# Splitting a feature table earlier, a third fold buffer, turned rows ahead of the sums, and weights split three chunks ahead, in a five-stage fp32 kernel on one core

## The chip, the cores and the metric

The kernel runs on one core of a Trainium2 chip. That core has five engines that run their own instruction streams and meet only at semaphores: TensorE (PE, matrix products, writes to PSUM), VectorE (DVE), ScalarE (ACT), GpSimd (POOL) and SyncE (SP, which here only issues transfers). SBUF is the working memory and PSUM holds eight banks of matmul results. The metric is the device time of one execution in microseconds (us).

## The reference, cut to what matters

Three parts follow one another; the output of one is the input of the next.

```python
# part 1: attention with sinks and a sliding window (B=2, H=8, S=768, head 64)
scores = q @ k.T / 8, kept where key < 4 or 0 <= query - key < 128
x = softmax(scores) @ v                      # -> (2, 768, 512)
# part 2: mixing over tokens and over channels
theta = x @ w_theta
y = w_tok_r @ (x * cos(theta)) + w_tok_i @ (x * sin(theta))
u = x + y
x2 = u + max(u @ w_ch, 0)
# part 3: real part of a 2-D Fourier transform, then an MLP
mixed = real(fft(fft(x2, axis=1), axis=2))   # tokens, features
u2 = x2 + mixed
un = (u2 - mean(u2)) / sqrt(var(u2) + 1e-6)
out = u2 + max(un @ w_ch1, 0) @ w_ch2        # 512 -> 2048 -> 512
```

Everything is held to fp32. Each fp32 operand of a product is written as a rounded part (`hi`) and a rest (`lo`), and each product is three matmuls: hi*hi, hi*lo, lo*hi.

## The kernel before, in words

The order of every engine's work is written out by hand in one function per engine; nothing is scheduled automatically. An engine's stream is strictly in order, so an instruction that waits for a semaphore holds back everything behind it on that engine.

**The pair that splits.** For every weight chunk or table, SP loads it into one of two staging buffers (`stage`, later `stage_mlp`, which lie in the same bytes), ACT writes the `hi` part (`split_hi`), and DVE (`split_lo`) or, for the MLP, POOL (`split_mlp`, L326) writes the `lo` part. SP may load chunk c only when chunk c-2 has been split. The chunks in order: two of `w_theta`, six of `w_tok`, two of `w_ch`, one feature table `dft_d`, three token tables `dft_s`, sixteen MLP chunks (each 128 columns of `w_ch1` and 128 rows of `w_ch2`).

**Stages on PE.** After attention come twelve steps of token mixing. Then follows the list `ORDER`: `ch` is a quarter of the channel mixing (four tiles of 12 matmuls each, in two PSUM banks, so tile i needs that DVE has emptied tile i-2: `x2_done`, L951), `dft_d` is the feature transform of one batch (`features`), `dft_s` is one tile of the token transform (`tokens`). The order is ch 0, 1, 2, dft_d 0, ch 3, dft_s 0, 1, dft_d 1, dft_s 2, 3, 4, 5. Then comes the MLP: three passes `c` over 512 tokens, each with sixteen steps `f`: `up(c, f)` (12 matmuls) and, two steps behind, `down(c, f-2)` (12 matmuls).

**The fold.** The feature transform does not read x2 but its sums and differences of mirrored tokens. `fold(k)` on POOL writes them to one of two buffers `fold_f` (L628, L629), `round_fold(k)` on ACT writes `fold_hi` (L788), `rest_fold(k)` on DVE writes `fold_lo` (L1023) and frees the buffer; k is 0 to 3 for the first batch, 4 to 7 for the second. Each needs one tile of channel mixing. The feature table itself (`cd_hi`, `cd_lo`) is built by ACT and DVE (L768 to L777, and L312 and L332), and POOL sets one column of it to zero (L648, L649). POOL also adds `x_hi` and `x_lo` for each of the sixteen tiles (`sum_x`, L617).

**The token stage.** For each of the six tiles t, PE turns x2 (transposes) and multiplies; ACT copies the results out (`copy_parts`); POOL combines them (`mixed_rows`, L638 to L642); DVE adds x2 and writes `u2` and its row sums (`sum_rows`, L1033, L1054). `tokens(t)` on PE needs `sum_rows(t-2)`. In between, the first 512 tokens are prepared for the MLP: DVE normalises 128 rows (`normalise`, L1065, `un_f`), PE turns them (`turn_un`, L1314), ACT and DVE split them (`round_un` L832, `rest_un` L1073, `un_lo`). `turn_un(0, 3)` stands in front of `tokens(5)` on PE and needs `normalise(0, 3)`. ACT also computes squares of the rows for the variance (`square_rows`, L819).

**Weights of the MLP.** `AHEAD = 2`: chunks 0 and 1 are split while the last two token tiles run, and chunk f+2 in step f of pass 0, on ACT behind the activation of step f (L885), then on POOL. The turned rows of the second pass, `un_lo[1]`, lie in the bytes of the staging buffers, so `rest_un(1, 0)` on DVE waits until all sixteen chunks are split; it stands in step f = 12, and PE's `turn_un(1, 1)`, one step later, needs it.

## Time and profile before

| | |
|---|---|
| Runs | 607.72 us median of 3 (607.08 to 609.77) |
| Profiled execution | 610.25 us, span of the core 608.3 us, mean granted PE clock 0.976 |
| PE busy | 578.8 us, 95% of the span |
| DVE, ACT, POOL busy | 272.0, 208.6, 234.3 us (45%, 34%, 39%) |
| HBM | 53 GB/s over the span |
| Chain that ended last | PE 76%, DVE 10%, POOL 6%, issue 5%, ACT 2%, DMA 1% |

The profiled execution is one execution; the time of a run is its span and some 2 us around it. "Busy" counts a matmul up to its modelled end, so matmuls that follow each other closely overlap, and their rate is read from their starts. The granted clock is what the chip gave TensorE in a stretch: 1.00 is 2.4 GHz, 0.50 is 1.2 GHz. The chain is followed back from the last instruction to what released it. Stages on PE, read from its starts: attention to 97.8 us, token mixing to 232.8, channel mixing, feature and token transform to 327.6, MLP to 602.5, last sums and writes to 608.3.

### The profile page before, as it was taken

The numbers are of one execution on the slowest core, as the hardware profiler recorded it, in microseconds if no ns is written. First come the engines' busy times: TensorE is split into PE (matmuls) and PEld (weight loads), VectorE is DVE, ScalarE is ACT, GpSimd is POOL, SyncE is SP. The second block draws the span as 40 slices with busy tenths as digits, with TensorE's granted clock in tenths as the row PEclk, the third lists the DMA queues.
The fourth block names the chain that finished last, engine by engine and source line by source line (L and its number), as shares of the span: only waits on it lengthen the run. The fifth ranks groups of instructions, "written<-read, shape, count | busy, mean of one in ns | idle before, by whom it ended". The sixth has DMA issues, their size and how long they took to land.

```text
span 608.3 us, 8921 instructions
## 1 busy us (share of the span) xinstructions
PE 578.8 (95%) x3503; PEld 483.6 (79%) x3503; DVE 272.0 (45%) x564; ACT 208.6 (34%) x509; POOL 234.3 (39%) x253
## 2 busy tenths in 40 slices
PE   7989998999999999799988999969999999999997
PEld 4767777888888888699976888858888888888885
DVE  6999979867485536454543111212211123201112
ACT  5898954343143214223545333311111111101110
POOL 7899986443242325655346544430100000200000
PEclk8999998999999999989997999979999999999999
DMA  8999011300000020310002333300100000100001
GB/s 202 255 203 264 3 53 53 103 36 36 0 2 1 1 87 6 133 36 1 1 2 70 103 105 103 103 1 1 69 1 0 1 1 1 70 1 0 1 1 70
DMA packets 10058, 33.12 MB, mean 54 GB/s; under 512 B 1424, under 2 KB 2064, under 8 KB 10000
## 3 DMA queue, kind: packets, MB, share of 16 engines
q1 hardware_dynamic: 9216, 30.58, 17.8%
q0 software_dynamic: 480, 1.57, 0.7%
q8 instruction: 28, 0.46, 0.3%
q10 hardware_dynamic: 320, 0.39, 0.2%
q14 instruction: 14, 0.11, 0.1%
HBM read 29.39 MB, written 3.15 MB: 53 GB/s over the span
## 4 chain that ended last, share of the span: by engine, by line
PE 76%; DVE 10%; POOL 6%; issue 5%; ACT 2%; DMA 1%; ACTq 0%; DVEq 0%; POOLq 0%
PE banks L1135 74%; DVE e_sb L913 3%; DVE pt_own L941 2%; DVE pt_prev L942 1%; POOL x_lo L556 1%; POOL w_lo L326 1%; PE banks L1314 1%; POOL mixed L638 1%; DMA q_in<-qT 1%; POOL x_f L568 1%; DMA stage<-dft_s 1%; PE banks L1223 1%; POOL x L617 1%; POOL mixed L640 1%; ACT x_hi L760 0%
## 5 line engine op out<-in xcount | busy, mean ns | idle before, releaser
L1116 DVE SCALAR_TENSOR_TENSOR h_lo<-banks,h_hi 128x512 fp32r<-128x512 f32 x48 | 33.2, 691 | 202.1 <-ACT h_hi L885 202.1
L885 ACT ACTIVATE h_hi<-banks 128x512 fp32r<-128x512 f32 x48 | 28.7, 598 | 214.1 <-PE banks L1135 214.1
L1135 PE MATMUL banks<-un_hi,w_hi 128*128 128x512 f32 x192 | 76.5, 398 | 2.9 <-POOL w_lo L326 2.9
L1135 PE MATMUL banks<-w_hi,h_hi 128*128 128x512 f32 x192 | 76.4, 398 | 0.0
L1135 PE MATMUL banks<-un_lo,w_hi 128*128 128x512 f32 x192 | 76.2, 397 | 0.0
L1135 PE MATMUL banks<-un_hi,w_lo 128*128 128x512 f32 x192 | 75.8, 395 | 0.0
L1135 PE MATMUL banks<-w_lo,h_hi 128*128 128x512 f32 x192 | 75.4, 393 | 0.0
L1135 PE MATMUL banks<-w_hi,h_lo 128*128 128x512 f32 x192 | 75.3, 392 | 0.0
L326 POOL TENSOR_TENSOR w_lo<-stage_mlp,w_hi 128x512 fp32r<-128x512 f32 x32 | 40.7, 1293 | 39.2 <-ACT w_hi L312 39.2
L1135 PE MATMUL banks<-tok_hi,z_hi 128*128 128x512 f32 x192 | 51.0, 347 | 0.8 <-DVE z_lo L1002 0.8
L1135 PE MATMUL banks<-tok_lo,z_hi 128*128 128x512 f32 x192 | 50.7, 345 | 0.0
L1135 PE MATMUL banks<-tok_hi,z_lo 128*128 128x512 f32 x192 | 49.7, 340 | 0.0
L673 POOL DMA_INDIRECT out<-u,token_of x6 | 6.0, 999 | 111.4 <-DVE u L1128 110.5
L690 ACT ACTIVATE e_sb<-e_sb,negmax 128x260 f32<-128x260 f32 (+1 forms) x96 | 46.4, 486 | 4.8 <-DVE negmax L913 4.1
L1135 PEld LDWEIGHTS banks<-un_hi,w_hi 128*128 128x128 f32 x192 | 36.7, 191 | 11.2 <-POOL w_lo L326 3.3
L1135 PEld LDWEIGHTS banks<-un_hi,w_lo 128*128 128x128 f32 x192 | 36.8, 191 | 8.2
L1135 PEld LDWEIGHTS banks<-un_lo,w_hi 128*128 128x128 f32 x192 | 36.8, 191 | 7.8
L1135 PEld LDWEIGHTS banks<-w_hi,h_lo 128*128 128x128 f32 x192 | 36.3, 189 | 8.0
L1135 PEld LDWEIGHTS banks<-w_hi,h_hi 128*128 128x128 f32 x192 | 36.5, 190 | 7.5
L1135 PEld LDWEIGHTS banks<-w_lo,h_hi 128*128 128x128 f32 x192 | 36.5, 190 | 7.5
L1135 PE MATMUL banks<-k_in,q_in 64*128 64x260 f32 (+1 forms) x192 | 32.7, 424 | 5.2 <-DVE negmax L913 2.1
L913 DVE CUSTOM_DVE_ANT_0 e_sb<-banks,mask 128x260 f32<-128x260 f32 (+1 forms) x96 | 34.8, 400 | 4.8 <-PE banks L1135 4.7
(165 smaller groups left out, 1196.1 us busy)
## 6 DMA issues: line engine op xcount, KB each, us to landing
stage_mlp<-w SPq DMA_DIRECT2D x16, 512.0 KB, 3.3
v_sb<-v SPq DMA_DIRECT2D x8, 576.0 KB, 22.1
stage<-w_tok SPq DMA_DIRECT2D x6, 768.0 KB, 4.3
k_in<-kT SPq DMA_DIRECT2D x14, 198.0 KB, 15.3
q_in<-qT SPq DMA_DIRECT2D x14, 192.0 KB, 16.5
stage<-dft_s SPq DMA_DIRECT2D x3, 768.0 KB, 5.7
out<-u SPq DMA_DIRECT2D x5, 256.0 KB, 2.1
stage<-w_theta SPq DMA_DIRECT2D x2, 512.0 KB, 11.1
```

Of the source, the lines that this page charges most:

```text
L326: last = nc.gpsimd.tensor_tensor(lo, src, hi.bitcast(F32), ALU.subtract)
L556: nc.gpsimd.tensor_tensor(duo_x(x_lo, d), x_t[:, d % 2], duo_x(x_hi, d).bitcast(F32), ALU.subtract).then_inc(xlo_done, 1)
L568: nc.gpsimd.tensor_tensor(xf_slot(t)[:], x_hi[b][:, :, cols].bitcast(F32), x_lo[b][:, :, cols].bitcast(F32), ALU.add).then_inc(xf_made, 1)
L617: nc.gpsimd.tensor_tensor(y, x_hi[b][:, m, cols].bitcast(F32), x_lo[b][:, m, cols].bitcast(F32), ALU.add).then_inc(x_summed, 1)
L638: nc.gpsimd.tensor_tensor(mx[:, 0:HALF_D].rearrange("p (i e) -> p i e", e=2), by_freq(c_part), by_freq(s_part), ALU.subtract)
L640: nc.gpsimd.tensor_tensor(mx[:, D:HALF_D:-1].rearrange("p (i e) -> p i e", e=2), by_freq(c_part), by_freq(s_part), ALU.add).then_inc(mixed ...
L690: last = nc.scalar.activation(e, e, ACT.Exp, bias=negmax[:, 2 * u + a:2 * u + a + 1], scale=-1.0, accum_out=rowsum[:, 2 * u + a, 0:1])
L885: nc.scalar.activation(h_hi[:, g % 3], bank[UP_BANK[g % 3]][:], ACT.Relu).then_inc(hhi_done, 1)
L913: last = nc.vector.tensor_tensor_reduce(out=e_sb[:, u % ER, a, 0:W], in0=bank[2 * (u % 2) + a][:, 0:W], in1=mask[:, min(j, 2), 0:W], scale ...
L941: nc.vector.tensor_tensor(pt_own[:, d % PTR, :, 0:n], rows, own_mask[:, kind, :, 0:n], ALU.mult)
L1116: nc.vector.scalar_tensor_tensor(out=h_lo[:, g % 3], in0=bank[UP_BANK[g % 3]][:], scalar=0.0, in1=h_hi[:, g % 3].bitcast(F32), op0=ALU.max ...
L1135: return pe.matmul(o, lhsT, rhs, start=start, stop=stop, skip_group_check=True)
```

## The change

It has five parts; no computation is added or taken away.

1. The feature table (`dft_d`) is split by ACT and DVE at the end of token mixing, ahead of the ScalarE copies that wait for its last matmul. For that the table moves in SBUF, away from the z buffers that mixing still reads. POOL does twelve `sum_x` and four folds ahead of its two small memsets of the table, instead of eight `sum_x`, the memsets, four `sum_x` and the folds.
2. `fold_f` has three buffers instead of two, `rest_fold` stands further back on DVE, and `features` on PE waits for `fold_lo` tile by tile instead of for all four at once.
3. On DVE, `rest_un` and `normalise` stand ahead of `sum_rows` in the token stage.
4. MLP chunks 0 and 1 are split by ACT in the last two parts of `dft_d 1` and by POOL behind `mixed_rows(1)`; chunk 2 in token tile 3; and in pass 0 chunk f+3 in step f (`AHEAD = 3`). The places of four weight pieces in SBUF change with that.
5. `square_rows(2)` to `(5)` move on ACT from the token stage into steps 0 to 3 of MLP pass 0, and their unused elementwise output goes to PSUM bank 7.

```diff
-        AHEAD = 2
+        EARLY, AHEAD = 2, 3
...
@@ pool, fold(k)
-                if k >= 2:
-                    pool.wait_ge(foldlo_done, k - 1)
+                if k >= FOLDS:
+                    pool.wait_ge(foldlo_done, k - FOLDS + 1)
...
-            for i in range(2 * ND):
+            for i in range(3 * ND):
                 sum_x(i)
+            for k in range(ND):
+                fold(k)
             pool.wait_ge(cd_made, 1)
             nc.gpsimd.memset(cd_lo[:, :, 1, 0:1].bitcast(F32), 0.0)
             nc.gpsimd.memset(cd_hi[:, :, 1, 0:1].bitcast(F32), 0.0).then_inc(cd_made, 1)
-            for m in range(ND):
-                sum_x(2 * ND + m)
-            for k in range(ND):
-                fold(k)
...
                 mixed_rows(t)
-                if t >= B * NH - AHEAD:
-                    split_mlp(pool, t - B * NH + AHEAD)
+                if t == 1:
+                    for f in range(EARLY):
+                        split_mlp(pool, f)
+                if t == NH:
+                    split_mlp(pool, EARLY)
...
@@ act, last step of token mixing
                     for i in range(2):
                         split_hi(act, first["ch"] + i)
+                    act.wait_ge(w_in[first["dft_d"] % 2], 16 * (first["dft_d"] // 2 + 1))
+                    mirror_table()
+                    split_hi(act, first["dft_d"])
+                    mirror_rest()
...
@@ act, dft_d and dft_s
                         if n and i == 3:
                             deviation(0)
+                        if n and i >= PARTS - EARLY:
+                            split_hi(act, first["mlp"] + i - PARTS + EARLY)
...
-                    if n >= 3:
-                        square_rows(n - 1)
-                    if n >= B * NH - AHEAD:
-                        split_hi(act, first["mlp"] + n - B * NH + AHEAD)
                     for m in UN_AFTER.get(n, ()):
                         round_un(0, m)
+                    if n == NH:
+                        split_hi(act, first["mlp"] + EARLY)
...
@@ act, MLP
                     if c == 0 and f + AHEAD < NF:
                         split_hi(act, first["mlp"] + f + AHEAD)
+                    if c == 0 and f < B * NH - 2:
+                        square_rows(2 + f)
...
@@ dve, last step of token mixing, ch, dft_s
                         split_lo(dve, first["ch"] + i)
+                    split_lo(dve, first["dft_d"])
...
-                        if n % 2 and m >= 2:
-                            rest_fold(n // 2 * ND + m - 2)
-                        if n == 2 and m < 2:
-                            rest_fold(m + 2)
+                        if n == 2:
+                            for k in ((0,), (1, 2), (3,), ())[m]:
+                                rest_fold(k)
...
-                    sum_rows(n)
                     for m in UN_AFTER.get(n, ()):
                         rest_un(0, m)
                         if m < 2:
                             normalise(0, m + 2)
+                    sum_rows(n)
...
@@ pe, features
-                pe.wait_ge(foldlo_done, ND * (b + 1))
                 for i in range(PARTS):
...
                     for kt in range(ND):
+                        if i == 0:
+                            pe.wait_ge(foldlo_done, ND * b + kt + 1)
```

What stands on ScalarE at the end of token mixing, before. `stage_59` and `stage_60` are the two staging buffers, `w_in0` and `w_in1` say that a load has landed, `x_hi` is the rounding of the mixed result, `cd_hi` the feature table, `cs_hi` a token table.

```order
L312 CAST wch_hi<-stage_60 128x1024 [waits w_in1]
L760 CAST x_hi_62<-banks 128x512 [waits mixed_mm]
L760 CAST x_hi_62<-banks 128x512 x3
L760 CAST x_hi_62<-banks 128x2x256 x2
L839 CAST signs_r<-signs 1x128 [waits zlo_i,signs_set,zlo_r,mixed_mm]
L768 CAST cd_hi<-stage_59 128x4x128 [waits w_in0]
L769 ACTIVATE cd_hi<-stage_59 128x4x128
L770 CAST cd_hi<-stage_59 128x2x2
L312 CAST cd_hi<-stage_59 128x4x128 [waits w_in0]
L312 CAST cd_hi<-stage_59 128x4x128
L312 CAST cd_hi<-stage_59 128x2x2
L312 CAST cs_hi<-stage_60 128x2x386 [waits w_in1]
```

The same place now:

```order
L317 CAST wch_hi<-stage_60 128x1024 [waits w_in1]
L743 CAST cd_hi<-stage_59 128x4x128 [waits w_in0]
L744 ACTIVATE cd_hi<-stage_59 128x4x128
L745 CAST cd_hi<-stage_59 128x2x2
L317 CAST cd_hi<-stage_59 128x4x128 [waits w_in0]
L317 CAST cd_hi<-stage_59 128x4x128
L317 CAST cd_hi<-stage_59 128x2x2
L750 CAST cd_lo<-cd_lo 128x4x128 [waits w_lo]
L751 ACTIVATE cd_lo<-cd_lo 128x4x128
L752 CAST cd_lo<-cd_lo 128x2x2
L784 CAST x_hi_62<-banks 128x512 [waits mixed_mm]
L784 CAST x_hi_62<-banks 128x512 x3
```

The six instructions that write `cd_hi` and the three that write `cd_lo` have moved ahead of the `x_hi` copies, which wait for the end of mixing, and ahead of both token tables.

VectorE in token tile 3, before. `un_lo` is `rest_un`, `un_f` is `normalise`, the rows that write `u_103` are `sum_rows`; the first two rows belong to tile 2.

```order
L1073 TENSOR_TENSOR un_lo_132<-banks,un_hi_130 128x4x128 [waits unhi_done]
L1065 TENSOR_SCALAR un_f<-u_103,less_mean,rstd 128x512 [waits un_mm]
L1033 ISA u_103,u_sum<-banks,mixed 128x512 [waits x2_turned,mixed_done]
L1033 ISA u_sum 128x1
L1033 ISA u_103,u_sum<-banks,mixed 128x512
L1033 ISA u_sum 128x1
L1033 ISA u_103,u_sum<-banks,mixed_zero 1x512 [waits row_done,zero_done]
L1033 ISA u_sum 1x1
L1054 TENSOR_SCALAR less_mean<-u_sum 128x2 [waits u2_done]
L1073 TENSOR_TENSOR un_lo_132<-banks,un_hi_130 128x4x128 [waits unhi_done]
L1065 TENSOR_SCALAR un_f<-u_103,less_mean,rstd 128x512 [waits un_mm]
```

And now, from the `un_lo` of tile 3 on:

```order
L1080 TENSOR_TENSOR un_lo_132<-banks,un_hi_130 128x4x128 [waits unhi_done]
L1072 TENSOR_SCALAR un_f<-u_103,less_mean,rstd 128x512 [waits un_mm]
L1040 ISA u_103,u_sum<-banks,mixed 128x512 [waits x2_turned,mixed_done]
L1040 ISA u_sum 128x1
L1040 ISA u_103,u_sum<-banks,mixed 128x512
L1040 ISA u_sum 128x1
L1040 ISA u_103,u_sum<-banks,mixed_zero 1x512 [waits row_done,zero_done]
L1040 ISA u_sum 1x1
L1061 TENSOR_SCALAR less_mean<-u_sum 128x2 [waits u2_done]
L1080 TENSOR_TENSOR un_lo_132<-banks,un_hi_130 128x4x128 [waits unhi_done] x2
```

The `un_lo` and `un_f` of tile 3 stood behind the three sums of tile 3 and stand ahead of them now.

GpSimd at the end of the token stage, before. The three rows of `mixed` are one `mixed_rows`, of tile 4 first and then of tile 5; `w_lo` rows in pairs are one MLP chunk each.

```order
L638 TENSOR_TENSOR mixed<-parts_sb 128x256 [waits u2_done,spart_done]
L640 TENSOR_TENSOR mixed<-parts_sb 128x256
L642 COPY mixed<-parts_sb 128x1
L326 TENSOR_TENSOR w_lo_139<-stage_mlp_128,w_hi_138 128x512 [waits w_hi]
L326 TENSOR_TENSOR w_lo_141<-stage_mlp_128,w_hi_140 128x512
L638 TENSOR_TENSOR mixed<-parts_sb 128x256 [waits u2_done,spart_done]
L640 TENSOR_TENSOR mixed<-parts_sb 128x256
L642 COPY mixed<-parts_sb 128x1
L326 TENSOR_TENSOR w_lo_143<-stage_mlp_129,w_hi_142 128x512 [waits w_hi]
L326 TENSOR_TENSOR w_lo_145<-stage_mlp_129,w_hi_144 128x512
```

GpSimd from `mixed_rows(1)` of the token stage on, now:

```order
L643 TENSOR_TENSOR mixed<-parts_sb 128x256 [waits spart_done]
L645 TENSOR_TENSOR mixed<-parts_sb 128x256
L647 COPY mixed<-parts_sb 128x1
L331 TENSOR_TENSOR w_lo_139<-stage_mlp_128,w_hi_138 128x512 [waits w_hi]
L331 TENSOR_TENSOR w_lo_141<-stage_mlp_128,w_hi_140 128x512
L331 TENSOR_TENSOR w_lo_143<-stage_mlp_129,w_hi_142 128x512 [waits w_hi]
L331 TENSOR_TENSOR w_lo_145<-stage_mlp_129,w_hi_144 128x512
L643 TENSOR_TENSOR mixed<-parts_sb 128x256 [waits u2_done,spart_done]
L645 TENSOR_TENSOR mixed<-parts_sb 128x256
L647 COPY mixed<-parts_sb 128x1
L643 TENSOR_TENSOR mixed<-parts_sb 128x256 [waits u2_done,spart_done]
L645 TENSOR_TENSOR mixed<-parts_sb 128x256
```

Chunks 0 and 1 stood behind `mixed_rows(4)` and `(5)`; they stand ahead of `mixed_rows(2)` now, and they wait for ACT's rounding (`w_hi`).

## Rows read from the trace of the kernel before

**Rows 1.** The page, part 1: busy us (share) and instructions of each engine.
```profile
PE 578.8 (95%) x3503; PEld 483.6 (79%) x3503; DVE 272.0 (45%) x564; ACT 208.6 (34%) x509; POOL 234.3 (39%) x253
```

**Rows 2.** Waits of PE, whole span: waiter <- releaser: us, times, longest.
```profile
PE banks L1135 <- DVE x L951: 5.3, 2, 4.3
PE banks L1314 <- DVE un_lo L1073: 5.2, 1, 5.2
PE banks L1135 <- POOL w_lo L326: 2.9, 1, 2.9
PE banks L1314 <- DVE un_f L1065: 2.5, 1, 2.5
```

**Rows 3.** Windows: stretch, us, PE PEld DVE ACT POOL busy (count), clock, DMA.
```profile
232.80:250.00 17.20, 16.16 (x94) 15.84 (x93) 12.29 (x18) 8.34 (x19) 10.62 (x12) 1.00 0.33 107
258.33:261.74 3.41, 3.41 (x12) 3.41 (x11) 2.06 (x3) 1.04 (x3) 3.41 (x4) 0.50 0.00 0
319.77:323.18 3.41, 3.41 (x18) 3.32 (x16) 2.18 (x7) 1.73 (x4) 2.51 (x2) 0.50 0.00 0
330.00:336.83 6.83, 6.17 (x15) 4.82 (x16) 0.71 (x2) 3.23 (x9) 3.13 (x3) 0.50 0.31 89
401.69:408.51 6.82, 3.76 (x11) 3.20 (x12) 2.43 (x4) 0.59 (x1) 2.12 (x2) 0.50 0.00 0
```

**Rows 4.** Timeline of PE: start, us, operation; first of channel mixing, first of features.
```profile
232.80 0.34 PE L1135 MATMUL banks<-x_hi,wch_hi 128*128 128x384 f32 x1
...
265.26 0.28 PE L1135 MATMUL banks<-cd_hi,fold_hi 128*128 128x258 f32 x1
```

**Rows 5.** Timeline of ACT, 205 to 262 us; in brackets idle before and releaser.
```profile
233.00 3.04 ACT L760 CAST x_hi<-banks 128x512 fp32r<-128x512 f32 x6 [15.36 <-PE banks L1135]
...
236.07 0.62 ACT L768 CAST cd_hi<-stage 128x512 fp32r<-128x512 f32 x1
...
246.04 0.89 ACT L312 CAST cs_hi<-stage 128x772 fp32r<-128x772 f32 x1 [6.81 <-DMA stage<-dft_s]
246.82 0.61 ACT L775 CAST cd_lo<-cd_lo 128x512 fp32r<-128x512 f32 x1
```

**Rows 6.** Timeline of DVE, the same stretch.
```profile
238.47 3.33 DVE L332 TENSOR_TENSOR cd_lo<-stage,cd_hi 128x512 fp32r<-128x512 f32 x3 [0.24 <-ACT cd_hi L312]
...
242.66 0.95 DVE L332 TENSOR_TENSOR cs_lo<-stage,cs_hi 128x772 fp32r<-128x772 f32 x1
...
255.02 1.77 DVE L1023 TENSOR_TENSOR fold_lo<-fold_f,fold_hi 128x768 fp32r<-128x768 f32 x1 [5.56 <-ACT fold_hi L788]
```

**Rows 7.** Timeline of POOL, the same stretch: four of the adds, half a fold.
```profile
248.20 3.95 POOL L617 TENSOR_TENSOR x<-x_hi,x_lo 128x384 f32<-128x384 f32 x4
252.07 1.04 POOL L628 TENSOR_TENSOR fold_f<-x 128x383 f32<-128x383 f32 x1
```

**Rows 8.** Transfers, 215 to 230 us: SP's issue, and median us to landing.
```profile
218.73 0.33 SPq L442 DMA_DIRECT2D stage<-dft_d  x1
stage<-dft_d SPq DMA_DIRECT2D x1, 512.0 KB, 3.7
```

**Rows 9.** Timeline of PE and DVE in the token stage, around tile 3's sums.
```profile
316.07 0.60 PE L1314 MATMUL banks<-eye_f,un_f 128*128 128x128 f32 x4
316.44 0.68 DVE L1033 CUSTOM_DVE_ANT_0 u<-banks,mixed_zero 1x512 f32<-1x512 f32 x1
318.32 0.79 DVE L1065 TENSOR_SCALAR un_f<-u,less_mean,rstd 128x512 f32<-128x512 f32 x1
```

**Rows 10.** Timeline of POOL where chunk 1 of the MLP is split.
```profile
328.12 2.49 POOL L326 TENSOR_TENSOR w_lo<-stage_mlp,w_hi 128x512 fp32r<-128x512 f32 x2 [0.26 <-ACT w_hi L312]
```

**Rows 11.** Timeline of ACT and POOL around the last chunk's split, pass 0.
```profile
393.72 0.60 ACT L885 ACTIVATE h_hi<-banks 128x512 fp32r<-128x512 f32 x1 [3.82 <-PE banks L1135]
400.12 1.13 ACT L312 CAST w_hi<-stage_mlp 128x512 fp32r<-128x512 f32 x2
401.33 2.48 POOL L326 TENSOR_TENSOR w_lo<-stage_mlp,w_hi 128x512 fp32r<-128x512 f32 x2 [3.37 <-ACT w_hi L312]
```

More of the change, by code:

```diff
@@ L196, in build @@
                enumerate((c - 4096, c - 2048, c + 28672, c + 28672 + 2048))]
-        cd_hi = at("cd_hi", C0, [P, ND, 2, FREQ], F32R)
-        cd_lo = at("cd_lo", C0 + 8256, [P, ND, 2, FREQ], F32R)
-        cs_hi = at("cs_hi", C0 + 16512, [P, NH, 2, HALF_S + 2], F32R)
-        cs_lo = at("cs_lo", C0 + 25792, [P, NH, 2, HALF_S + 2], F32R)
-        signs = at("signs", C0 + 35072, [P, P])
-        signs_r = at("signs_r", C0 + 35584, [P, P], F32R)
-        mid_hi = [at(f"mid_hi{b}", C0 + 36096 + b * 2112, [P, FREQ], F32R) for b in range(B)]
-        mid_lo = [at(f"mid_lo{b}", C0 + 36096 + b * 2112 + 1056, [P, FREQ], F32R) for b in range(B)]
-        square = at("square", C0 + 40320, [P, D])
-        fold_f = at("fold_f", C0 + 45056, [P, 2, 2, HALF_S])
+        cs_hi = at("cs_hi", C0 + 4096, [P, NH, 2, HALF_S + 2], F32R)
+        cs_lo = at("cs_lo", C0 + 4096 + 9280, [P, NH, 2, HALF_S + 2], F32R)
+        square = at("square", C0 + 22656, [P, D])
+        cd_hi = at("cd_hi", C0 + 24704, [P, ND, 2, FREQ], F32R)
+        cd_lo = at("cd_lo", C0 + 24704 + 8256, [P, ND, 2, FREQ], F32R)
+        signs = at("signs", C0 + 41216, [P, P])
+        signs_r = at("signs_r", C0 + 41728, [P, P], F32R)
+        mid_hi = [at(f"mid_hi{b}", C0 + 42240 + b * 2112, [P, FREQ], F32R) for b in range(B)]
+        mid_lo = [at(f"mid_lo{b}", C0 + 42240 + b * 2112 + 1056, [P, FREQ], F32R) for b in range(B)]
+        FOLDS = 3
+        fold_f = at("fold_f", C0 + 46464, [P, FOLDS, 2, HALF_S])
         stage_mlp = [at(f"stage_mlp{i}", stage0 + i * 4 * 2 * D, [P, 2 * D]) for i in range(2)]
@@ L733, in _, with mirror_table, mirror_rest @@
                     copy_xtok(0)
+            def mirror_table():
+                src = stage[first["dft_d"] % 2][:, 0:4 * HALF_D].rearrange("p (e k c i) -> p e k c i", e=2, k=2, c=2)
+                nc.scalar.copy(cd_hi[:, 2:4, :, 0:P], src[:, 0])
+                nc.scalar.mul(cd_hi[:, 2:4, :, P:HALF_D], src[:, 1], -1.0)
+                nc.scalar.copy(cd_hi[:, 2:4, 0, HALF_D:FREQ], src[:, 0, :, 1, 0:2])
+            def mirror_rest():
+                act.wait_ge(w_lo, first["dft_d"] + 1)
+                nc.scalar.copy(cd_lo[:, 2:4, :, 0:P], cd_lo[:, 0:2, :, 0:P].bitcast(F32))
+                nc.scalar.mul(cd_lo[:, 2:4, :, P:HALF_D], cd_lo[:, 0:2, :, P:HALF_D].bitcast(F32), -1.0)
+                nc.scalar.copy(cd_lo[:, 2:4, 0, HALF_D:FREQ],
+                               cd_lo[:, 0:2, 0, HALF_D:FREQ].bitcast(F32)).then_inc(cd_made, 1)
             for t in range(B * NS):
@@ L765, in _ @@
             act.wait_ge(zlo_i, B * NS)
-            def mirror_table():
-                src = stage[first["dft_d"] % 2][:, 0:4 * HALF_D].rearrange("p (e k c i) -> p e k c i", e=2, k=2, c=2)
-                nc.scalar.copy(cd_hi[:, 2:4, :, 0:P], src[:, 0])
-                nc.scalar.mul(cd_hi[:, 2:4, :, P:HALF_D], src[:, 1], -1.0)
-                nc.scalar.copy(cd_hi[:, 2:4, 0, HALF_D:FREQ], src[:, 0, :, 1, 0:2])
-            def mirror_rest():
-                act.wait_ge(w_lo, first["dft_d"] + 1)
-                nc.scalar.copy(cd_lo[:, 2:4, :, 0:P], cd_lo[:, 0:2, :, 0:P].bitcast(F32))
-                nc.scalar.mul(cd_lo[:, 2:4, :, P:HALF_D], cd_lo[:, 0:2, :, P:HALF_D].bitcast(F32), -1.0)
-                nc.scalar.copy(cd_lo[:, 2:4, 0, HALF_D:FREQ],
-                               cd_lo[:, 0:2, 0, HALF_D:FREQ].bitcast(F32)).then_inc(cd_made, 1)
             def round_fold(k):
@@ L818, in square_rows @@
                     act.wait_ge(stats_done, 2 * t + mirror)
-                    nc.scalar.activation(square[:], u2[:, n], ACT.Square, bias=less_mean[:, n:n + 1],
+                    nc.scalar.activation(square[:] if t < 2 else bank[7][:], u2[:, n], ACT.Square, bias=less_mean[:, n:n + 1],
                                          accum_out=squares[:, n:n + 1]).then_inc(stats_done, 1)
@@ L1082, in _ @@
                             ch_tile(n * ND + m)
[L1083 to L1085 removed]
+                        if n == 0 and m == 3:
+                            split_lo(dve, first["dft_s"])
+                        if n == 1 and m == 1:
                             split_lo(dve, first["dft_s"] + 1)
[L1087 to L1090 removed]
+                        if n == 2:
+                            for k in ((0,), (1, 2), (3,), ())[m]:
+                                rest_fold(k)
                         if n == 2 and m == 3:
                             split_lo(dve, first["dft_s"] + 2)
+                        if n == 3 and m:
+                            rest_fold(ND + m - 1)
                     if n == 3:
[L1094 to L1095 removed]
+                        rest_fold(2 * ND - 1)
                 elif kind == "dft_d":
```

31 lines of the change are left out of this document (12 added, 19 removed).

## The prediction, made before the changed kernel was run

> **What bounds the kernel now.** I read the page first: PE is busy 578.8 us of 608.3 [rows 1], so a change that leaves its matmuls alone can only win what PE stands still, or what it runs slowly. Second, the waits of PE. Behind the attention there are only four of any size: 5.3 us for x2 in the channel mixing (two waits), 2.5 us for the normalised rows in the token stage, 2.9 us for the first MLP chunks, 5.2 us for the turned rows of pass 1 [rows 2], together 15.9 us. Third, the granted clock over windows: it is 0.50, that is 1.2 GHz, in four stretches behind token mixing, each at one of the four longest single waits; elsewhere, also across the shorter x2 wait of 1.0 us at 241 us, it is 1.00 [rows 3]. A half clock costs half of the time in which PE works in it: (3.41 + 3.41 + 6.17 + 3.76) / 2 = 8.4 us [rows 3]. So 15.9 + 8.4 = 24.3 us lie in four places, and the question is what is late next in each.
>
> The Trainium skill ("TensorE: Matmul & The Clock Gate", section Terms) gives the penalty of throttled time as that time times one minus the clock ratio. By that rule the four stretches, 20.5 us long, cost 10.2 us, where the rows count only the 16.75 us in which PE worked.
>
> **Place 1, the feature table and the folds.** Channel mixing starts at 232.80 and features at 265.26, 32.5 us later [rows 4]. Between them stand 144 matmuls; 94 took 16.16 us of busy time at full clock [rows 3], 0.172 us each, so 24.8 us without a wait. The excess is 7.7 us (5.3 waited, 1.7 clock, the rest the drain before each wait; I count 7.4). Its chain: ACT writes the table only at 236.07, its `cs_hi` waits 6.81 us for a load until 246.04, and the last `cd_lo` part stands behind it [rows 5]. POOL's memsets wait for that, then come four adds (3.95 us) and the fold (2 x 1.04) [rows 7]; DVE waits 5.56 us for the first fold until 255.02 [rows 6], with the emptying of the next PSUM bank queued behind, for which PE waits.
>
> Now: the table's load is issued at 218.73 and lands 3.7 us later [rows 8], at 222.4. ACT's `cd_hi` part takes from 236.07 to DVE's start at 238.47, 2.4 us, DVE's part 3.33, and ACT's `cd_lo` part from 246.82 to POOL's first add at 248.20, 1.4 us [rows 5 to 7]: 7.1 us, so done by 229.5, inside ACT's idle 15.36 us that end at 233.00 [rows 5]. The margin is 3.5 us; were it gone, ACT would hold the six `x_hi` copies. Moved with it on the SP queue: the load behind the table's split goes out some 13 us earlier (228 instead of 241.8), which only helps. POOL does twelve adds, 3 x 3.95 = 11.9 us from 233.05 or up to 12.9 with DVE beside it, until 245 to 246; then folds 0, 1, 2 until 252. Fold 3 needs `rest_fold(0)`, which DVE does behind `ch_tile(8)` at about 252.2. DVE's `rest_fold` takes 0.95 us alone (by its twin `cs_lo`) and 1.77 with POOL working [rows 6]. So folds 1 and 2 are rested by 256 to 257.8, then tile 10, then fold 3 by 259.2 to 260. PE, without a wait before, is at features at 232.8 + 24.9 = 257.7 and at its fourth k tile 1.1 us later (9 matmuls), at 258.8. It waits 0.4 to 1.2 us there; I take 1.1. If POOL comes 1.5 us later than this, the wait is 2.6 us, and the clock may fall again (1.7 us): bound 4.3. The lower bound is 0. Gain 7.4 - 1.1 = **6.3 us** (3.1 to 7.4). The second batch's folds stay hidden, since `features 1` comes a token stage later.
>
> **Place 2, turned rows first.** `turn_un(0, 3)` waited until 319.16 because `un_f` (until 319.11) stood behind the sums of tile 3, whose last add runs at 316.44 [rows 9]. With `un_lo` and `un_f` ahead, it is ready when PE arrives. What is late next is `tokens(5)` itself: it needs those same sums, ready at 317.12, while PE, which began the turn before at 316.07, arrives 2 x 0.44 us later, at 316.95 [rows 9]. That leaves 0.2 us. Two things lengthen it: `un_f` now beside POOL's `mixed_rows(3)`, and the splits of chunks 0 and 1, 2 x 2.49 us of POOL [rows 10], which wait for ACT's rounding near the end of `features 1` and can hold `mixed_rows(2)`, queued behind, by a microsecond or so. I take 0.5 us (0.2 to 2). Wait 2.5, clock 1.7: gain 4.2 - 0.5 = **3.7 us** (0.5 to 4).
>
> **Place 3, the first chunks.** POOL split chunk 1 at 328.12 to 330.6, for which PE waited [rows 10]. Chunks 0, 1 and 2 are now done before the MLP begins, chunk 2 between `mixed_rows(3)` and `(4)`, which is needed only by the second `up`. Next in line is `up(0, 2)`, which needs `sum_rows(5)`. Before, `mixed_rows(5)` ended just ahead of 328.12 [rows 10], so its two adds of 0.68 ended by 329.5. An MLP step of 24 matmuls takes 0.60 + 1.13 + 3.82 us, less 0.1 of overlap [rows 11], 5.4 us, so an `up` 2.7; the first began 2.9 + 2.7 us before 330.6, at 325.0. The sums are thus ready 4.5 us into the MLP and wanted at 5.4: covered by 0.9 us. ACT's moved squares, four MLP steps with two 512-column operations each (0.60 us and the read of a sum, under 1 us each), make 3.7 us with `h_hi` and the split in a step of 5.4: hidden. Gain 2.9 waited + 3.1 clock = **6.0 us** (3 to 6).
>
> **Place 4, the last chunk.** It is split behind `h_hi` of step 13 (ACT 400.12, POOL 401.33 to 403.8), and `un_lo` behind it [rows 11]. Three ahead, it follows step 12's `h_hi` at 393.72: ACT until 395.35, POOL until 398.0, `un_lo` (512 columns, 0.68 as in rows 9) until 398.7. Before, it ended at 403.8 + 0.8 = 404.6, and PE, having waited 5.2 us [rows 2], had been there since 399.4. The wait goes, with 0.7 us to spare. Gain 5.2 + 1.9 = **7.1 us** (4.5 to 7.3).
>
> **The sum.** 6.3 + 3.7 + 6.0 + 7.1 = 23.1 us. The profiled execution has a span of 608.3 and a time of 610.25; it would become 587.1. The runs' median is 607.72, 2.5 lower, so the forecast is **584.6 us**.
>
> **The rivals.**
> *The fold chain is the new bound.* Twelve adds and four folds stand in one POOL row ahead of the fourth k tile, and the memsets behind them gate features. The contention row (1.77 against 0.95) speaks for it, POOL's idling while `rest_fold(0)` runs against. At the bound it costs 3.2 us more than taken: 587.8.
> The Trainium skill ("GPSIMD Engine Reference", section 8, Key points) says that GpSimd shares its SBUF interfaces with VectorE and contends with instructions of two SBUF inputs. By it every one of the four `fold_lo` would take its long duration, which is this rival; the trace's `fold_lo` at 1.77 us agrees.
> *The token stage keeps a real wait.* `mixed_rows(2)` or `(3)` is held longer behind the splits than I count, PE waits 2 us and the clock falls once more: 3.2 us more, 587.8.
> *The last chunk is still late.* The spare 0.7 us at place 4 is small. If ACT or POOL comes 1 to 3 us later the wait is up to 2.4 us with a fallen clock: 588 to 589.
> *No gain from the clock.* If the low stretches were a matter of load and not of waits, 8.4 us would stay: 593.0. Rows 3 speak against it: every one lies at a wait.
> *Slower.* With chunk f+3 rounded in step f over only two staging buffers, ACT can block on the load, with `h_hi(f+1)` queued behind it. The load goes out when POOL has split f+1, 0.60 + 1.13 + 2.48 = 4.2 us into step f-2 [rows 11], and lands 3.7 us later [rows 8]; ACT wants it 0.6 us into step f, 2 x 5.4 - 4.2 + 0.6 = 7.2 us after the issue. Each us beyond costs PE one us in each of thirteen steps; from 1.8 us on (a landing of 9.0 us) the gain is gone, at 2.5 us the time is 617. No load of 512 KB here took so long [rows 8].
>
> **How the numbers follow.** Forecast 0.62, fold chain 0.12, token stage 0.10, last chunk 0.08, clock stays 0.05, slower 0.02, and 0.01 for no change. The upper end of 590.5 takes in the first four cases; the lower end of 582.2 is all 24.3 us gone with 1 us of spread of the runs. A measurement can tell about 0.5%, 3 us, from no change; every case but the last two is faster by more: faster 0.96, same 0.02, slower 0.02.
>
> **What would show it.** In the changed trace: the `cd_lo` rows of ACT end before 231 us; the waits of PE for x2, `w_lo`, and `un_lo` are gone, and one of 0.4 to 1.2 us for `fold_lo` stands at the first part of features; features start at 257.5 to 258.5; a wait of under 1 us for `u` stands before the last token tile; no clock of 0.50 between 102 and 600 us. A wait of over 2 us in any of the four places, or a new one in steps 0 to 4 of the MLP, would make a term wrong; a low clock without a wait would make the second half of the sum wrong.

## The result and the profile after

The changed kernel takes 584.05 us (median of 4 runs, 583.74 to 584.34), the kernel before 607.46 in the same comparison: a ratio of 0.9607 (0.9582 to 0.9632). The forecast was 584.6 us.

The page of the changed kernel (part 1 as in [rows 1], then two lines of the 40 slices):

```profile
span 582.6 us, 8919 instructions
PE 568.0 (97%) x3503; PEld 474.6 (81%) x3503; DVE 272.0 (47%) x564; ACT 208.4 (36%) x509; POOL 237.0 (41%) x253
...
PE   6989998999999999999999999999999999999997
PEclk9999999999999999999999999999999999999999
```

PE does the same 3503 matmuls in 10.8 us less busy time than in [rows 1], and the rest of the 25.7 us of span is standing that is gone. What PE still waits for (waiter <- releaser: us in all, times, longest):

```profile
PE banks L1142 <- DVE negmax L919: 2.7, 9, 0.8
PE banks L1142 <- DMA q_in<-qT: 1.6, 2, 0.9
PE banks L1142 <- DVE idle L903: 1.5, 1, 1.5
...
PE banks L1142 <- DVE fold_lo L1030: 0.5, 1, 0.5
PE banks L1381 <- DVE u_sum L1040: 0.3, 1, 0.3
```

All four lines of [rows 2] are gone. The first three lines here belong to attention, and waits for the same three stood in the kernel before too. Behind token mixing only the last two are left, 0.8 us. The clock of the same stages (windows: stretch, us, busy of PE, PEld, DVE, ACT, POOL, granted clock, DMA share, GB/s):

```profile
250.20:257.50 7.30, 6.82 (x43) 6.61 (x41) 6.64 (x8) 2.59 (x4) 6.21 (x7) 1.00 0.00 0
257.50:312.30 54.80, 54.51 (x415) 50.26 (x416) 29.48 (x60) 23.96 (x61) 32.23 (x31) 1.00 0.13 39
312.30:380.83 68.53, 68.53 (x306) 56.66 (x305) 12.54 (x25) 27.98 (x58) 35.51 (x29) 1.00 0.29 85
380.83:580.00 199.17, 197.97 (x881) 162.51 (x879) 39.55 (x62) 24.34 (x43) 6.00 (x6) 1.00 0.04 14
```

It is 1.00 throughout, where [rows 3] had four stretches of 0.50. To say where time went I use five marks on PE in every run: the first matmul of channel mixing, the first of features (`cd_hi,fold_hi`), the first `un_hi,w_hi` of the MLP, `turn_un(1, 1)` in pass 0, and the last matmul of the MLP. The table gives the us between marks, read from PE's starts:

| kernel | mixing to features | to MLP | to `turn_un(1, 1)` | to last matmul | median, us |
|---|---|---|---|---|---|
| before | 32.46 | 59.61 | 79.88 | 199.35 | 607.46 |
| changed | 24.97 | 56.53 | 68.53 | 197.58 | 584.05 |
| `u_table` | 27.42 | 56.53 | 68.52 | 197.55 | 586.99 |
| `u_folds` | 26.51 | 55.75 | 68.52 | 197.56 | 586.74 |
| `u_one` | 33.06 | 55.74 | 68.53 | 197.55 | 591.60 |
| `quiet` | 25.91 | 55.73 | 68.53 | 197.55 | 584.84 |
| `u_sums` | 24.96 | 60.67 | 69.40 | 197.55 | 589.94 |
| `u_square` | 24.97 | 57.29 | 68.62 | 197.55 | 585.71 |
| `u_early` | 24.97 | 57.01 | 72.47 | 197.55 | 588.81 |
| `u_last` | 24.96 | 56.53 | 73.89 | 200.27 | 591.90 |
| `last_fill` | 25.91 | 56.53 | 73.90 | 197.57 | 590.29 |
| `fill` | 32.45 | 58.11 | 79.04 | 197.57 | 604.00 |
| `b_order` | 33.27 | 58.95 | 80.38 | 199.18 | 608.96 |
| `b_pair` | 33.19 | 55.75 | 73.89 | 199.15 | 599.75 |

Between the first and the last mark lie 23.7 us. The other 2.0 us of span lie ahead of channel mixing, where the change takes nothing off PE. The profiled execution of before ran at a clock of 0.50 from 97.90 to 101.31, that of the changed kernel did not; that makes at most 3.41 / 2 = 1.7 us. The rest is spread: without a stretch of 0.50 near 97 us, channel mixing began at 230.40 in `last_fill` and at 231.80 in `u_last`. The medians differ by 23.4.

The marks come from one execution each and are spread too. `last_fill` has its edit in the MLP, yet 25.91 stands in its first column:

```profile
239.40 3.80 DVE L337 TENSOR_TENSOR cs_lo<-stage,cs_hi 128x772 fp32r<-128x772 f32 x1
...
243.72 0.45 PE L1142 MATMUL banks<-x_hi,wch_hi 128*128 128x384 f32 x1 [0.67 <-DVE x L957]
```

VectorE's `cs_lo` took 3.80 us where it took 1.86 in the changed kernel, and PE waited 0.67 us for x2 behind it. So a difference of under 1 us in the first column counts only where a wait that belongs to the edit stands beside it.

### The profile page after: what moved, and what is told of

It is laid out like the page before. It is cut to its first block, busy times and chain, and to the rows that moved or that the text cites. A ratio compares the mean times of both kernels' runs of the same rounds, so it can differ in the third digit from the quotient of the medians.

```text
span 582.6 us, 8919 instructions
## 1 busy us (share of the span) xinstructions
PE 568.0 (97%) x3503; PEld 474.6 (81%) x3503; DVE 272.0 (47%) x564; ACT 208.4 (36%) x509; POOL 237.0 (41%) x253
## 4 chain that ended last, share of the span: by engine, by line
PE 83%; DVE 9%; POOL 3%; issue 2%; DMA 1%; SPq 1%; DVEq 0%; ACT 0%; POOLq 0%
PE banks L1142 81%; DVE e_sb L919 3%; DVE pt_own L947 2%; DVE pt_prev L948 1%; DMA q_in<-qT 1%; POOL x_lo L561 1%; POOL x_f L573 1%; PE banks L1230 1%; PE banks L1321 1%; SPq L460 1%; DVE fold_lo L1030 1%; POOL e_sb L540 0%; DVE u L1135 0%; PE banks L1381 0%; PE banks L1384 0%
## 5 line engine op out<-in xcount | busy, mean ns | idle before, releaser
L1142 PE MATMUL banks<-un_hi,w_hi 128*128 128x512 f32 x192 | 75.1, 391 | 0.0
L1142 PE MATMUL banks<-un_lo,w_hi 128*128 128x512 f32 x192 | 75.0, 391 | 0.0
```

Of the source, the lines that this page charges most:

```text
L1142: return pe.matmul(o, lhsT, rhs, start=start, stop=stop, skip_group_check=True)
```

## The experiments

Medians below are of 4 runs (10 for `b_order`); before, run beside them, had 608.04, 609.28 and 608.07 us in the three comparisons.

**`u_table`: the table late again.** In the changed kernel, on ACT (DVE's `cd_lo` part goes back to the channel mixing likewise):

```diff
@@ act, last step of token mixing
-                    act.wait_ge(w_in[first["dft_d"] % 2], 16 * (first["dft_d"] // 2 + 1))
-                    mirror_table()
-                    split_hi(act, first["dft_d"])
-                    mirror_rest()
@@ act, ch 0 and ch 1
+                        mirror_table()
+                        split_hi(act, first["dft_d"])
...
+                        mirror_rest()
```

> The changed kernel, with only the feature table split late again (on ACT and DVE inside channel mixing, as before); the three fold buffers, GpSimd's folds ahead of its memsets, the late places of fold_lo on DVE and the tile-wise wait stay. Theory A, the late table alone was the cause of place 1: all of its 6.9 us comes back, 591 us against 584.05. Theory B, the table did harm only because GpSimd's memsets and adds stood between it and the folds, and because DVE waited for the first fold ahead of a PSUM emptying: only the 1.0 us wait for x2 behind DVE's 3.3 us table split comes back, and at most 1 us at features, 585 to 586 us.

Measured: 586.99 us, ratio 0.9646 (0.9624 to 0.9668), between the two theories and 1.0 us above the range of B. The marks give 2.4 us back. PE's waits:

```profile
PE banks L1141 <- DVE x L957: 1.9, 2, 1.0
PE banks L1141 <- DVE fold_lo L1029: 0.5, 1, 0.5
```

Two waits for x2 of up to 1.0 us, the wait for `fold_lo` as in the changed kernel, and no stretch of 0.50. The late table by itself is not the 6.9 us that theory A puts on place 1.

**`u_folds`: the table early, the rest of place 1 as before**, that is two buffers, POOL's four adds behind the memsets, `rest_fold` at its old places and one wait for all four folds:

```diff
-        FOLDS = 3
+        FOLDS = 2
...
@@ pe, features
+                pe.wait_ge(foldlo_done, ND * (b + 1))
```

> The counterpart of u_table: the changed kernel with the feature table split early, but everything else of place 1 as before (two fold buffers, GpSimd's memsets after eight adds and its folds after twelve, the early places of fold_lo on DVE, one wait of TensorE for all four). Theory B, each half of place 1's change does most of it alone, since the wait came from the two together (u_table gave back 2.4 of 6.9 us): the folds come at 243.5 us as in the changed kernel, fold_lo 0 at about 248, 0 to 0.7 us of wait for x2 or fold_lo: 584 to 585 us. Rival, the fold order gave the remaining 4.5 us: 588.5 us.

Measured: 586.74 us, ratio 0.9617 (0.9583 to 0.9651), again between the two theories. By the marks only 0.8 us (26.51 + 55.75 against 24.97 + 56.53) come from this stretch, where PE waits once, 1.1 us for x2; the profiled execution also had a stretch of 0.50 at 97 us. So 0.8 us by the marks and 2.7 by the medians bound it. Which of the pieces taken back makes it, no run tells.

**`u_one`: both halves of place 1 taken back together.**

> The changed kernel with the whole of place 1 taken back: the table is built in the channel mixing and the folds have two buffers, their old order and one wait for all four. Places 2 to 4 stay. Taken back alone, the table cost 2.4 us between the marks of the trace (mixing start to second transform) and the old folds 0.8. Theory A (each half hides behind the other, as both come late to the same wait): together they cost the 6.9 us that lie between before and after over the same stretch, x_hi or fold_lo is waited for over 5 us in all and the clock falls once near 256 us: 590.5 to 591.5 us. Theory B (the halves add, 3.2 us, and the rest of the 6.9 came from something else): 586.8 to 588.5 us.

Measured: 591.6 us, ratio 0.9727 (0.9709 to 0.9746). The wait, and the window of clock 0.50 from where PE works again:

```profile
PE banks L1144 <- DVE x L960: 5.3, 2, 4.3
...
255.68:260.53 4.85, 4.85 (x15) 4.85 (x16) 3.50 (x3) 1.47 (x3) 4.85 (x5) 0.50 0.00 0
```

The first line is the one of [rows 2] again, to the tenth. By the marks the two halves cost 2.4 and 0.8 us alone and 7.3 together (33.06 + 55.74 against 24.97 + 56.53): 4.8 more waited (5.3 less 0.5) and 4.85 / 2 = 2.4 of clock make 7.2. Theory A stands: each half hides behind the other, and neither alone shows what the place is worth.

**`quiet`: POOL held back while DVE rests the first four folds.**

```diff
+            pool.wait_ge(foldlo_done, ND)
             for m in range(ND):
                 sum_x(3 * ND + m)
```

> The changed kernel, with GpSimd waiting for the fourth fold_lo before its last four adds, so that it stands still while DVE writes fold_lo 1 to 3. Theory, fold_lo is long (1.75 us against 0.95) because GpSimd works beside it: fold_lo 1 to 3 take 0.95 to 1.3 us, the 0.5 us wait of TensorE in features goes: 583.5 us. Rival, the length of fold_lo has another cause: still 1.75 us each, 584.05 us or, where the adds come late for channel tile 12, more.

Measured: 584.84 us, ratio 0.9591 (0.9557 to 0.9625), not to be told from the changed kernel. DVE in the changed kernel:

```profile
250.20 0.95 DVE L1030 TENSOR_TENSOR fold_lo<-fold_f,fold_hi 128x768 fp32r<-128x768 f32 x1
...
252.28 3.49 DVE L1030 TENSOR_TENSOR fold_lo<-fold_f,fold_hi 128x768 fp32r<-128x768 f32 x2
...
256.16 1.30 DVE L1030 TENSOR_TENSOR fold_lo<-fold_f,fold_hi 128x768 fp32r<-128x768 f32 x1
```

and in this run:

```profile
253.05 2.66 DVE L1031 TENSOR_TENSOR fold_lo<-fold_f,fold_hi 128x768 fp32r<-128x768 f32 x2
...
256.10 0.94 DVE L1031 TENSOR_TENSOR fold_lo<-fold_f,fold_hi 128x768 fp32r<-128x768 f32 x1
```

One `fold_lo` takes 0.95 us while POOL stands, 1.75 (3.49 / 2) while it folds or adds, 1.30 with POOL in part of it. With POOL held back the last one is back at 0.94, and the wait for `fold_lo` is gone: the second column has 55.73 where it had 56.53, 0.8 us less. That much the contention costs on PE's path. The Trainium skill ("GPSIMD Engine Reference", section 8, Key points) says that GpSimd contends with VectorE's instructions of two SBUF inputs; these rows agree.

The first column is 0.9 us longer (25.91), but not by this edit: the wait of 0.67 us for x2 that makes it stands at 243.94, ahead of the adds that are held back, and `last_fill` has the same one. Over both columns the time is thus 81.64 us against 81.50, and the medians cannot tell the 0.8 us. The 583.5 us of the theory were not reached; its cause, POOL beside VectorE, is shown by the durations.

**`u_sums`: the sums ahead of the turned rows again.**

```diff
+                    sum_rows(n)
                     for m in UN_AFTER.get(n, ()):
                         rest_un(0, m)
                         if m < 2:
                             normalise(0, m + 2)
-                    sum_rows(n)
```

> The changed kernel, with only sum_rows ahead of the turned rows again on DVE in the token stage. Theory: place 2 returns, a wait of about 2.5 us for un_f before the last turn, and 1.7 us of half clock behind it, less the 0.3 us that is waited now: 584.05 + 3.9 = 588 us (587 to 588.5). Rival, the clock does not fall because the other places no longer stand near it: 586.3 us. Rival, ACT's and GpSimd's new order hides the wait anyway: 584 us.

Measured: 589.94 us, ratio 0.9684 (0.9651 to 0.9717). The wait and the window of clock 0.50 behind it:

```profile
PE banks L1321 <- DVE un_f L1072: 2.3, 1, 2.3
...
312.40:319.23 6.83, 6.83 (x28) 5.99 (x27) 2.46 (x7) 0.74 (x2) 1.11 (x2) 0.50 0.05 17
```

The marks give 4.1 + 0.9 = 5.0 us: the wait is about the predicted one, the clock cost more than the 1.7 us of [rows 3], since the low stretch is twice as long and PE works through all of it. It reaches 1.8 us into the MLP, which begins at 317.43, so the third column shows 0.9 of it. The median lies above the range of 587 to 588.5 for that reason. One of the four runs took 586.86 us at a mean granted clock of 1.00, 2.8 us over the changed kernel; the other three took 589.56 to 590.57 at 0.991 to 0.994. So the wait alone and the wait with a slow clock both occur in one kernel.

**`b_order`: the same reordering, alone, in the kernel before.**

> The kernel before with one edit, sum_rows behind rest_un and normalise on DVE. Theory, place 2 stands alone: wait 2.5 us and clock 1.7 us go, about 0.3 us stay: 608 - 3.9 = 604.1 us. Rival, what is won there is waited for at place 3, since TensorE reaches the MLP earlier while chunk 1 is split by GpSimd at its own time: 606 to 608 us.

Measured: 608.96 us (10 runs), ratio 0.9993 (0.9974 to 1.0012). The wait for `un_f` is gone, and nothing is won. PE:

```profile
319.62 0.65 PE L1373 MATMUL banks<-eye_f,x 128*128 128x128 f32 x4 [0.83 <-DVE u_sum L1033]
...
325.90 0.50 PE L1135 MATMUL banks<-un_hi,w_hi 128*128 128x512 f32 x1 [2.42 <-POOL w_lo L326]
...
332.29 0.79 PE L1135 MATMUL banks<-un_hi,w_hi 128*128 128x512 f32 x1 [3.33 <-POOL w_lo L326]
```

and ACT, ahead of chunk 0:

```profile
320.58 0.72 ACT L819 ACTIVATE square<-u,less_mean 128x512 f32<-128x512 f32 x1 [2.25 <-DVE less_mean L1054]
...
322.15 1.12 ACT L312 CAST w_hi<-stage_mlp 128x512 fp32r<-128x512 f32 x2
```

PE waits 5.7 us for chunks 0 and 1 where it waited 2.9 [rows 2]. The sums, now later on DVE, hold ACT's squares 2.25 us, and chunk 0 stands in ACT's row behind the squares. What the reordering takes out of one wait, 2.5 us, comes back in the next, 2.8 us, and 0.83 us for the sums of tile 3 come on top. The stretch of 0.50 behind the first wait (1.7 us) is gone for it, so that from features to `turn_un(1, 1)` the marks differ by 0.2 us (139.33 against 139.49).

**`u_early`: the early splits taken back.**

```diff
-                if t == 1:
-                    for f in range(EARLY):
-                        split_mlp(pool, f)
-                if t == NH:
-                    split_mlp(pool, EARLY)
+                if t >= B * NH - 2:
+                    split_mlp(pool, t - B * NH + 2)
...
```

ACT's parts of the three chunks move with it, those of chunks 0 and 1 into the last two token tiles and that of chunk 2 into step 0 of the MLP.

> The changed kernel with the place of the early splits alone taken back: chunks 0 and 1 are split in the last two token tiles, chunks 2 and 3 in step 0 of the MLP; the squares stay out of the token stage. Theory A (place 3 was the late splits): chunk 0 or 1 is waited for some 2.9 us and the clock falls once near 325 us, together 4 to 6 us: 588 to 590 us. Theory B (with the squares gone from ScalarE's queue the chunks come in time even from there, the early place bought nothing): 584 to 585 us and no wait for w_lo.

Measured: 588.81 us, ratio 0.9684 (0.9661 to 0.9707). Two waits for `w_lo`, and the window of clock 0.50 behind the longer one:

```profile
PE banks L1139 <- POOL w_lo L331: 2.3, 2, 1.9
...
318.50:321.91 3.41, 3.41 (x10) 2.63 (x9) 0.00 (x0) 1.26 (x3) 2.19 (x3) 0.50 0.50 157
```

2.3 + 3.41 / 2 = 4.0 us, and the marks give 0.5 + 3.9 = 4.4. Theory A stands.

**`u_square`: the squares back in the token stage.**

```diff
+                    if n >= 3:
+                        square_rows(n - 1)
                     for m in UN_AFTER.get(n, ()):
                         round_un(0, m)
...
```

The squares of tile 5 follow behind the last tile, and the unused output goes to SBUF again.

> The changed kernel with the squares of tiles 2 to 5 back in the token stage, into SBUF as before, and the rest kept, so that the first three chunks still are split early. Theory A (only the chunks had to leave the squares' queue): ScalarE has idle stretches of 2.3 and 3.8 us there, each more than the 1.8 us of a tile's squares, so 584 to 585 us. Theory B (the squares wait 2.2 us for less_mean at the head of the queue and the rounding of un stands behind them, as the first chunk did when the sums alone were moved): TensorE waits 1.5 to 2.7 us for un_hi or for h_hi, 586 us or more, with a stretch of halved clock near 312 us.

Measured: 585.71 us, ratio 0.9628 (0.9608 to 0.9648). PE waits nowhere for `un_hi` or `h_hi`; the longest wait of the token stage is

```profile
309.98 0.66 PE L1382 MATMUL banks<-eye_f,x 128*128 128x128 f32 x4 [0.75 <-DVE u_sum L1041]
```

0.75 us where it was 0.3, and the marks give 0.8 us over the changed kernel. The medians stand 1.7 us apart. The profiled execution had a stretch of 0.50 at 96.9 us, but a run at a mean granted clock of 1.00 took 585.86 us as well, so where the other 0.9 us come from is open. Theory B's waits do not come; theory A's range is missed by 0.7 us of median. With the chunks early, where the squares stand matters little.

**`u_last`: from step 1 on, chunk f+2 in step f** (chunk 2 stays early):

```diff
-                    if c == 0 and f + AHEAD < NF:
-                        split_hi(act, first["mlp"] + f + AHEAD)
+                    if c == 0 and 1 <= f and f + 2 < NF:
+                        split_hi(act, first["mlp"] + f + 2)
```

> The changed kernel, with MLP chunk f+2 instead of f+3 split in step f of pass 0 from step 1 on; chunks 0, 1 and 2 stay early. Theory: only place 4 returns, a wait of 5.2 us for un_lo in step 13 and half clock behind it for 1.9 us of loss: 584.05 + 7.1 = 591 us. Rival, the turned rows were late for another reason than the last chunk: no change, 584 us.

Measured: 591.9 us, ratio 0.9729 (0.9712 to 0.9747). The wait, and the window from PE's return to the end of clock 0.50:

```profile
PE banks L1321 <- DVE un_lo L1080: 5.2, 1, 5.2
...
387.18:392.88 5.70, 5.70 (x16) 4.64 (x17) 1.60 (x3) 0.59 (x1) 0.00 (x0) 0.50 0.00 0
```

By the marks 5.4 + 2.7 = 8.1 us: the wait of [rows 2] again, and 5.70 / 2 = 2.85 of clock where [rows 3] had 1.9.

**`last_fill`: `u_last` with 21 spare matmuls in front of the turn that waits.** They write a PSUM bank that nothing reads, so PE is busy where it would stand.

```diff
+                if t == 5:
+                    pe.wait_ge(hlo_done, 12)
+                    for _ in range(21):
+                        mm(bank[5][:], eye_r[:], w1_hi[0][:].rearrange("p k i -> p (k i)"), start=True, stop=True)
                 pe.wait_ge(un_done, t + 1)
```

> u_last (591.9 us) with 21 spare matmuls of 512 columns, some 4.8 us, ahead of the one wait that is left at place 4. Theory, half clock costs what the rows count when nothing else is near its limit, and only overlapped other waits in the run with four fillings: the stretch at 0.50 goes and 2.7 us with it, 589.2 us. Rival, half clock after a wait is partly free in general, since the engines beside TensorE use it to catch up: 590.5 us or more.

Measured: 590.29 us, ratio 0.9689 (0.9656 to 0.9721). The stretch of 0.50 is gone and of the wait 0.3 us are left; the spare work takes its place to the hundredth (73.90 against 73.89), and behind it the time is that of the changed kernel (197.57). So 2.7 us of place 4 in `u_last` are clock and come from PE having stood. The medians stand 1.6 us apart, the ratios to the runs of before beside them 0.0040, or 2.4 us, so the medians alone would not decide between 589.2 and the rival's 590.5; the marks do.

**`fill`: the kernel before with spare matmuls at all four places** (23, 13, 11 and 21, written as above).

> The kernel before, with spare matmuls ahead of the four longest waits of TensorE behind token mixing (23 of 384 columns, 13 of 384, 11 of 512, 21 of 512, some 4.0, 2.3, 2.5 and 4.8 us, written to PSUM banks that are free there and never read). No wait is shortened. Theory, the clock falls because TensorE stands still: the four stretches at 0.50 go, worth 8.4 us less about 0.5 us that features then wait for the folds: 607.5 - 7.9 = 599.6 us (599 to 601). Rival, the clock falls by load or by itself: 607.5 us or slightly more, with stretches of 0.50 still there.

Measured: 604.0 us, ratio 0.9929 (0.9911 to 0.9946). No stretch of 0.50 is left between 15 and 600 us, so its cause was PE standing, but the gain is 4.0 us, not 7.9. What PE still waits for:

```profile
PE banks L1135 <- DVE x L951: 2.6, 3, 1.1
...
PE banks L1135 <- POOL w_lo L326: 1.9, 2, 1.6
```

The marks divide it: place 1 gained nothing (32.45 against 32.46), since PE, at full clock, came sooner to DVE's fold row and waited 0.44 and 1.14 us there; place 2 gained 1.5 us; place 3 0.8, as `up(0, 2)` now waits 1.61 us for its own chunk; place 4 1.8. In places 1 and 3 the slow clock lay over a second lateness that only a fix of the feeding engines takes away.

**`b_pair`: the kernel before with places 2 and 3 only.** This is `u_one` with the edit of `u_last`.

> Only places 2 and 3 changed against before: place 1 taken back as in the run above, and from step 1 on each weight chunk is split two steps ahead as before. The reordering alone gained nothing (0.9993), since DVE's later sums hold up ScalarE's squares and these the first chunk. Theory A (the reordering pays once the chunks and the squares are out of that queue): this kernel is 8 us over the run above and about 9.5 us under before: 598 to 600 us, with no wait for un_f or for the first two chunks. Theory B (what the two places win is again waited for later, at the last chunk or in the features): 603 us or more.

Measured: 599.75 us, ratio 0.9858 (0.9832 to 0.9884), 8.3 us under before beside it. Waits for `un_f` and `w_lo` are gone; x2 and `un_lo` stand as in [rows 2]:

```profile
PE banks L1144 <- DVE x L960: 5.3, 2, 4.3
PE banks L1323 <- DVE un_lo L1082: 5.2, 1, 5.2
...
394.25:397.66 3.41, 3.26 (x10) 2.80 (x11) 1.75 (x4) 0.59 (x1) 0.00 (x0) 0.50 0.00 0
```

The reordering that gained nothing alone is part of 8.3 us here (9.3 by the marks, of the 9.5 expected). Theory A stands.

## Why the prediction came out right, and which steps did not

*The bound, read first, held.* The time was in PE's four standings and the slow clock behind them: 15.9 + 8.4 us were expected there, and the changed kernel has 0.8 us of waits left behind token mixing and no clock under 1.00.

*Place 1: 6.3 predicted, 6.7 found* (7.49 less 0.79, the residual wait, which stands in the next column: 56.53 against the 55.74 of `u_one`, which has none there). The chain went in the order written. ACT and DVE, in the changed kernel:

```profile
220.20 0.62 ACT L743 CAST cd_hi<-stage 128x512 fp32r<-128x512 f32 x1 [4.56 <-DMA stage<-dft_d]
...
222.61 1.37 DVE L337 TENSOR_TENSOR cd_lo<-stage,cd_hi 128x512 fp32r<-128x512 f32 x3 [4.76 <-ACT cd_hi L317]
...
225.07 0.18 ACT L752 CAST cd_lo<-cd_lo 128x4 fp32r<-128x4 f32 x1
231.00 1.57 ACT L784 CAST x_hi<-banks 128x512 fp32r<-128x512 f32 x3 [5.75 <-PE banks L1142]
```

The table is done at 225.2, where the text had 229.5, and ACT still idles 5.75 us, where a margin of 3.5 was counted. Of the 4.3 us some 2.0 are this whole execution's earlier start of channel mixing; another 2.0 are DVE's part, 1.37 us where the text took the 3.33 of [rows 6]. That row had POOL adding beside it, and POOL stands now. Features began 24.97 us after channel mixing (24.9 in the text), and the wait at the fourth k tile was

```profile
257.51 0.39 PE L1142 MATMUL banks<-cd_hi,fold_hi 128*128 128x258 f32 x1 [0.50 <-DVE fold_lo L1030]
```

0.50 us, at the lower end of 0.4 to 1.2, where 1.1 was taken. The rival "the fold chain is the new bound" had the right mechanism and its price was not reached: the contention of `fold_lo` is there, 1.75 us in two of the four and not in the first (0.95), and holding POOL back gave the 0.8 us of this wait and no more.

*Place 2: 3.7 predicted, 3.9 found* (3.08 + 0.79). The next thing late was `tokens(5)` for the sums of tile 3, as said, 0.3 us where 0.5 was taken. What the text did not see is that this place pays only with the next one: `b_order` shows the reordering alone at nothing. The text priced it as a term of its own; that the term came out is luck in so far as the change also moved the first chunks.

*Places 3 and 4: 13.1 predicted, 13.1 found* between the marks (from the start of the MLP 279.23 us to the last matmul before, 266.11 after). No wait at `up(0, 2)`. At the last chunk, DVE:

```profile
379.43 0.69 DVE L1080 TENSOR_TENSOR un_lo<-banks,un_hi 128x512 fp32r<-128x512 f32 x1 [2.56 <-POOL w_lo L331]
```

It ends at 380.12, and PE is at `turn_un(1, 1)` at 380.83: 0.7 us to spare, as in the text. With ACT's squares in the MLP, ACT's row in steps 1 and 2 is

```profile
321.29 0.69 ACT L829 ACTIVATE banks<-u,less_mean 128x512 f32<-128x512 f32 x1
...
324.59 1.14 ACT L317 CAST w_hi<-stage_mlp 128x512 fp32r<-128x512 f32 x2 [1.15 <-DMA stage_mlp<-w]
```

and hidden: ACT waits 1.15 us for one load and PE for nothing.

*The "slower" rival was built wrongly.* It let ACT block on the load because chunk f+3 is rounded in step f over two buffers. But its load goes out once chunk f+1 is split, which is now done in step f-2; in the kernel before chunk f+2 needed the split of chunk f, done in step f-2 as well. The slack is the same, so the distance adds no risk of its own. The one wait of 1.15 us bears out that nothing built up. The support that the text took from [rows 8], that no load of 512 KB here took as long as 9.0 us, was wrong: rows 8 show one load, and the page of the kernel before has

```profile
stage<-w_theta SPq DMA_DIRECT2D x2, 512.0 KB, 11.1
```

These two loads go out at 10.55 us, among those of attention; the median of the sixteen MLP chunks was 3.3 us.

*The step that failed: the price of the clock as a term that adds.* The sum took 8.4 us of clock and 15.9 us of waits as separable. Taken back one by one in the changed kernel, places 1, 2, 3 and 4 cost 7.3, 5.0, 4.4 and 8.1 us by the marks, 24.8 together, near the 23.7 found. But `fill` gave back only 4.0 of the 8.4 once the standing was filled, and the clock's price behind the same wait changed with the length of the stretch: 1.6 us behind 5.2 us of waiting in `b_pair` (199.15 less 197.55), 2.7 in `u_last`. So the sum's total was right because the change takes away every cause, the late feeders and PE's standing; the division between wait and clock in it was not. Had the change only kept PE busy, the same rows would have foretold 8 us and brought 4.

The Trainium skill ("TensorE: Matmul & The Clock Gate", section Terms) puts the penalty at the throttled time by one minus the clock ratio: 3.4 us for the 6.83 of `u_last`, where PE's work in it gives 2.85 and the marks show 2.7. For the whole kernel before it gave 10.2 us, further from the 4.0 of `fill` than the rows' 8.4. Counting only the time in which PE works is nearer: close for one stretch, and about double for the four of `fill`.

*What lay outside the sum.* The profiled execution would have become 587.1 and was 584.34 (span 582.6). Of these 2.8 us, 2.0 lie ahead of channel mixing, up to 1.7 of them the stretch of 0.50 at 97.90 of before, which the text's view of the clock began behind. The step from the profiled execution to the median took 2.5 us off for it without saying what it was. Other executions show such a stretch or do not (`u_folds` and `u_square` have it at 97 us, `b_order` at 99), so it is spread and not the change. Features therefore also began at 255.77, outside the 257.5 to 258.5 named as a sign, though at the distance named. Two small slips in the text change nothing: its first five chances add up to 0.97, not 0.96, and its lower end would be 582.4, not 582.2.
